# Reordered loads, transpositions and last output tiles in a fused attention and two-MLP kernel

## What was changed

The first block's queries are loaded by ScalarE's queue instead of SyncE's. The third block's keys and queries are loaded ahead of the first block's sinks and of the coefficients. In TensorE's loop the first transposition of block i-1 stands ahead of the scores of block i (of the first `up` tiles, in the last two passes); before, it did so at i = 1 alone. ScalarE does the matching copy of the last block ahead of `head(0)`. The last two `down` tiles of the second MLP are interleaved: banks 0 to 2 of the one, banks 0 to 2 of the other, then bank 3 of both. The last row of the output is copied and stored in two halves, the second by ScalarE's queue.

```diff
             def load_v(i):
...
                 sp.dma_start(v_sb[:, u], heads(here, here + BLK)).then_inc(v_in[u], 16)
+
+            def load_sinks(i):
+                b, t = divmod(i, NT)
+                u = i % VB
                 if t < VB:
+                    sinks = v_t[b, 0:NS, :].rearrange("p (h d) -> p h d", d=VD)[:, :, 0:D]
                     for j in range(2):
-                        sp.dma_start(vp_sb[HB:PART, u, j, :, 0:D], heads(0, NS)[:, :, 0:D]).then_inc(v_in[u], 16)
+                        sp.dma_start(vp_sb[HB:PART, u, j, :, 0:D], sinks).then_inc(v_in[u], 16)
...
-            for j in range(4):
-                dst, src = ((k_sb, k_f), (q_sb, q_f))[j % 2]
-                sp.dma_start(dst[:, 0, HALVES[j // 2]], src[0, :, HALVES[j // 2]]).then_inc(first_in[j], 16)
+            for j in range(2):
+                sp.dma_start(k_sb[:, 0, HALVES[j]], k_f[0, :, HALVES[j]]).then_inc(first_in[2 * j], 16)
             load_qk(1)
             load_v(0)
+            load_qk(2)
+            load_sinks(0)
             sp.dma_start(coef[:, 0:4], coef_a.partition_broadcast(128)).then_inc(coef_in, 16)
             sp.dma_start(coef[:, 4:6], coef_b.partition_broadcast(128)).then_inc(coef_in, 16)
-            load_qk(2)
             n = 0
             for i in range(2, NB):
                 if i + 1 < NB:
                     load_qk(i + 1)
                 load_v(i - 1)
+                load_sinks(i - 1)
...
             for n in range(NC * 4):
                 sp.wait_ge(o_copied[n % 4], n // 4 + 1)
-                sp.dma_start(out[n * 128:(n + 1) * 128, :], out_tile(n)).then_inc(stored[n % 4], 16)
+                cols = slice(0, DM // 2 if n == NC * 4 - 1 else DM)
+                sp.dma_start(out[n * 128:(n + 1) * 128, cols], out_tile(n)[:, cols]).then_inc(stored[n % 4], 16)
...
+            def down2_last_two():
+
+                pe.wait_ge(glo2_done, NTILE - 1)
+                for j in range(3):
+                    down2_bank(NTILE - 2, j)
+                pe.wait_ge(glo2_done, NTILE)
+                for j in range(3):
+                    down2_bank(NTILE - 1, j)
+                down2_bank(NTILE - 2, 3)
+                down2_bank(NTILE - 1, 3)
...
             for i in range(NB + 2):
                 if i == 1:
                     keep_busy(2, O_BANK)
-                    turn_half(0, 0)
+                turn_half(i - 1, 0)
                 if i < NB:
                     for p in pairs(i, 0) + pairs(i, 1):
                         scores(p)
                 else:
                     up(0, 2 * (i - NB))
-                if i != 1:
-                    turn_half(i - 1, 0)
                 weigh_half(i - 2, 1)
...
-            for n in range(2 * NTILE):
+            for n in range(2 * NTILE - 2):
                 if n < NTILE:
                     down1_tile(n)
                 else:
                     down2_tile(n - NTILE)
                 up_any(n + LEAD)
+            down2_last_two()
...
         @block.scalar
         def _(act):
+            for j in range(2):
+                act.dma_start(q_sb[:, 0, HALVES[j]], q_f[0, :, HALVES[j]]).then_inc(first_in[2 * j + 1], 16)
             act.preload_act_table_set("natural_log_exp_and_others")
...
+            copy_half(NB - 1, 0)
             head(0)
-            copy_half(NB - 1, 0)
             invert(0)
...
+                    if c == NC - 1 and j == 3:
+                        nc.scalar.activation(out_tile(j)[:, 0:DM // 2], ps[:, j, 0:DM // 2], ACT.Copy).then_inc(o_copied[j], 1)
+                        nc.scalar.activation(out_tile(j)[:, DM // 2:], ps[:, j, DM // 2:], ACT.Copy).then_inc(half_copied, 1)
+                        act.wait_ge(half_copied, 1)
+                        act.dma_start(out[TOKENS - 128:, DM // 2:], out_tile(j)[:, DM // 2:]).then_inc(half_stored, 16)
+                    else:
+                        nc.scalar.activation(out_tile(j), ps[:, j, :], ACT.Copy).then_inc(o_copied[j], 1)
```

More of the change, by code:

```diff
@@ L167, in sink_attention_two_mlps @@
         stored = [sem(f"stored{i}") for i in range(4)]
+        half_copied = sem("half_copied")
+        half_stored = sem("half_stored")
         block = ctx.enter_context(nc.Block())
@@ L290, in _ @@
                 sp.wait_ge(o_copied[n % 4], n // 4 + 1)
-                sp.dma_start(out[n * 128:(n + 1) * 128, :], out_tile(n)).then_inc(stored[n % 4], 16)
+                cols = slice(0, DM // 2 if n == NC * 4 - 1 else DM)
+                sp.dma_start(out[n * 128:(n + 1) * 128, cols], out_tile(n)[:, cols]).then_inc(stored[n % 4], 16)
             for j in range(4):
                 sp.wait_ge(stored[j], 16 * NC)
+            sp.wait_ge(half_stored, 16)
         @block.gpsimd
@@ L525, in down1_tile, with down2_bank @@
                 last.then_inc(down1, 1)
+            def down2_bank(n, j):
+                c, f = divmod(n, FT)
+                if f == 0:
+                    if c == 0:
+                        pe.wait_ge(y_lo, NC * KT)
+                    else:
+                        pe.wait_ge(o_copied[j], c)
+                g = slice(j * 128, (j + 1) * 128)
+                k = 0
+                for gt, wt in ((g_hi, wo_hi(f)), (g_lo, wo_hi(f)), (g_hi, wo_lo(f))):
+                    last = nc.tensor.matmul(ps[:, j, :], gt[:, n % 2, g], wt,
+                                            start=(f == 0 and k == 0), stop=(f == FT - 1 and k == 2))
+                    k += 1
+                if j == CH // 128 - 1:
+                    last.then_inc(down2, 1)
+                elif f == FT - 1:
+                    last.then_inc(o_bank, 1)
             def down2_tile(n):
@@ L533, in down2_tile @@
                 for j in range(CH // 128):
[L534 to L547, removed]
+                    down2_bank(n, j)
+            def down2_last_two():
[7 more added lines that the diff above has]
+                down2_bank(NTILE - 1, 3)
             pe.wait_ge(idle_ready, 1)
@@ L715, in out_copy @@
                         act.wait_ge(stored[j], 16 * c)
-                    nc.scalar.activation(out_tile(j), ps[:, j, :], ACT.Copy).then_inc(o_copied[j], 1)
+                    if c == NC - 1 and j == 3:
[3 more added lines that the diff above has]
+                        act.dma_start(out[TOKENS - 128:, DM // 2:], out_tile(j)[:, DM // 2:]).then_inc(half_stored, 16)
+                    else:
+                        nc.scalar.activation(out_tile(j), ps[:, j, :], ACT.Copy).then_inc(o_copied[j], 1)
             relu(0)
```

## What the kernel has to compute

```python
scores = scale * np.matmul(q, k.transpose(0, 1, 3, 2))
keep = is_sink | in_window
scores = np.where(keep, scores, -1000000000.0)
a = np.exp(scores - np.max(scores, axis=-1, keepdims=True))
a = a / (np.sum(a, axis=-1, keepdims=True) + 1e-09)
x = np.matmul(a, v)                     # then (1536 tokens, 512)
h = x @ w_in
P = a[0] + a[1] * h + a[2] * h**2 + a[3] * h**3
Q = 1.0 + np.abs(b[0]) * np.abs(h) + np.abs(b[1]) * h**2
x = (P / (Q + 1e-6)) @ w_out
h = np.maximum(x @ w_in_2, 0.0)
out = h * h @ w_out_2
```

## Where the time went without the edit

| | |
|---|---|
| median of 3 runs | 613.65 us (611.55 to 613.76) |
| profiled execution, its own time | 614.05 us |
| span of the profile | 612.3 us |
| granted TensorE clock, mean | 0.994 |
| TensorE busy | 600.3 us (98%) |
| VectorE busy | 390.7 us (64%) |
| ScalarE busy | 305.7 us (50%) |
| GpSimd busy | 147.9 us (24%) |
| HBM read, written | 26.61 MB, 3.15 MB |

### Its profile

One profiled execution on the slowest core, in us unless ns is written; L12 is line 12 of the kernel. 1 busy time (PEld: TensorE's weight loads), 2 busy tenths in 40 slices (PEclk: granted clock), 3 DMA queues, 4 the chain that ended last, 5 costly groups with the idle time before them and its releaser, 6 DMA issues.

```text
span 612.3 us, 10596 instructions
## 1 busy us (share of the span) xinstructions
PE 600.3 (98%) x4220; PEld 496.4 (81%) x4220; DVE 390.7 (64%) x741; ACT 305.7 (50%) x533; POOL 147.9 (24%) x170
## 2 busy tenths in 40 slices
PE   7998999999999999999999999999999999999997
PEld 6877888777888888888888888888888888888886
DVE  4678889999999998879998664444222222222222
ACT  5786875767787777667776341222222222212221
POOL 3777914221000000000004578874000000000000
PEclk9899999999999999999999999999999999999999
DMA  6577521111000000000001233330010000100001
GB/s 216 195 222 230 166 60 52 52 35 52 1 1 1 1 0 2 0 2 0 1 1 35 70 98 92 101 89 0 1 69 1 0 1 0 71 1 0 1 0 69
DMA packets 17185, 30.44 MB, mean 50 GB/s; under 512 B 2544, under 2 KB 3056, under 8 KB 17136
## 3 DMA queue, kind: packets, MB, share of 16 engines
q1 hardware_dynamic: 17136, 29.76, 15.8%
HBM read 26.61 MB, written 3.15 MB: 49 GB/s over the span
## 4 chain that ended last, share of the span: by engine, by line
PE 94%; issue 3%; ACT 2%; SPq 1%; DMA 1%
PE ps L502 43%; PE ps L520 22%; PE ps L542 21%; PE ps L460 3%; PE ps L432 2%; PE ps L400 1%; ACT pt_sb L613 1%; PE ps L469 1%; DMA k_sb<-in_k_f_dram 1%; PE ps L407 0%; ACT p_sb L606 0%; SPq L271 0%; SPq L260 0%; ACT raw L716 0%; SPq L274 0%
## 5 line engine op out<-in xcount | busy, mean ns | idle before, releaser
L502 PE MATMUL ps<-x_hi,wi_hi 128*128 128x512 f32 x384 | 150.2, 391 | 0.0
L502 PE MATMUL ps<-x_hi,wi_lo 128*128 128x512 f32 x384 | 150.0, 391 | 0.0
L502 PE MATMUL ps<-x_lo,wi_hi 128*128 128x512 f32 x384 | 149.4, 389 | 0.0
L865 DVE TENSOR_TENSOR g_lo<-pv,g_hi 128x512 fp32r<-128x512 f32 x48 | 35.3, 735 | 172.0 <-ACT g_hi L705 172.0
L705 ACT ACTIVATE g_hi<-pv 128x512 fp32r<-128x512 f32 x48 | 30.4, 633 | 198.3 <-PE ps L542 190.4
L520 PE MATMUL ps<-g_hi,wo 128*128 128x512 f32 x384 | 127.4, 393 | 0.5
L542 PE MATMUL ps<-wo,g_hi 128*128 128x512 f32 x384 | 126.1, 390 | 0.0
L520 PEld LDWEIGHTS ps<-g_hi,wo 128*128 128x128 f32 x384 | 72.1, 188 | 18.5 <-issue 3.6
L502 PEld LDWEIGHTS ps<-x_lo,wi_hi 128*128 128x128 f32 x384 | 72.5, 189 | 15.3
L502 PEld LDWEIGHTS ps<-x_hi,wi_lo 128*128 128x128 f32 x384 | 72.1, 188 | 15.1
L542 PEld LDWEIGHTS ps<-wo,g_hi 128*128 128x128 f32 x384 | 72.1, 188 | 15.1
(11 more groups left out here) (64 smaller groups left out, 795.1 us busy)
## 6 DMA issues: line engine op xcount, KB each, us to landing
raw<-in_w_in_dram SPq DMA_DIRECT2D x32, 256.0 KB, 3.0
raw<-in_w_out_dram SPq DMA_DIRECT2D x32, 256.0 KB, 2.7
v_sb<-in_v_t_dram SPq DMA_DIRECT2D x12, 264.0 KB
out_dram<-raw SPq DMA_DIRECT2D x12, 256.0 KB, 2.3
k_sb<-in_k_f_dram SPq DMA_DIRECT2D x11, 272.0 KB, 4.9
q_sb<-in_q_f_dram SPq DMA_DIRECT2D x11, 256.0 KB, 5.1
k_sb<-in_k_f_dram SPq DMA_DIRECT2D x2, 136.0 KB, 2.2
q_sb<-in_q_f_dram SPq DMA_DIRECT2D x2, 128.0 KB, 2.7
```

The costliest lines, as they stand in the source:

```text
L502: last = nc.tensor.matmul(ps[:, bank, :], wt[:, f, w], xt[:, d, t], start=(k == 0), stop=(k == 3 * KT - 1))
L865: nc.vector.tensor_tensor(g_lo[:, n % 2, :], pv[:, n % 2, :], fl(g_hi[:, n % 2, :]), ALU.subtract).then_inc(glo2_done, 1)
```

## On the chip

The kernel now needs 1.3% more time.

The changed kernel takes 620.77 us (median; 620.61 to 621.89) beside 613.70 us (611.55 to 614.26) for the kernel before: a ratio of 1.0129, with a 95% interval of 1.0102 to 1.0156. It is slower by some 7 us.

What follows compares the result with a forecast made beforehand. TensorE was taken to set the time, busy 600.3 of 612.3 us. Savings of 0.5 (keys), 1.2 (copy), 1.1 (clock) and 0.1 (end) summed to 2.9 us off 613.65, giving 610.8 us, within 608.3 to 613.4.

Steps and rivals of the forecast that it cites:

- The step that failed: Second transposition of each block: ScalarE's copy would be covered by scores and the other weighing, saving 1.2 of 1.5 us.
- The wait for the keys: Opening: TensorE's 1.1 us wait for the third block's keys would go with an earlier load; 0.5 us counted.
- The clock: 14 to 22 us: a shorter key wait might avoid the clock's fall; half a chance gave 1.3 us, 1.1 counted.
- The price of 2.6 us: 14 to 22 us: cost put on the low clock, the block there lasting 8.7 us instead of some 6.0.
- The end: Behind the last matmul: the first half of the output copy could start its store earlier, at most 0.1 us.
- The strongest way to the slower side: First weighing: late sinks and values idle TensorE, low clock holds another block, some 616.7 us; slower by over 0.5%: 0.05.

## Looking back

### Why the prediction was wrong

**The main cause.** The transposition in front of the scores makes a block one serial loop: transposition, scores, masks, normalisation, the third pair's exponentials, ScalarE's copy, the next transposition. In the changed kernel TensorE waits 9.1 us for that copy, 1.5 us before. Moving the transposition forward alone, with ScalarE's last copy and with the old loads and the old end, took 621.01 us (ratio 1.0156); the changed kernel with these two put back and nothing else took 612.59 us (ratio 0.9999, interval 0.9982 to 1.0015). Moving the copy ahead of the third pair's exponentials, with the transposition left in front, brought the wait to 1.4 us and the time to 615.05 us, 5.7 of the 7 us; what is left stands in the gaps of the last section.

**The step that failed** is the one that said that the copy is covered, since scores and a weighing now stand between a block's two transpositions, and that 1.2 us of the 1.5 us wait are saved. At that place it held: the wait ahead of second transpositions fell from 1.5 to 0.43 us. But both transpositions use the same two PSUM banks in turn, and the scores that were moved away had covered the other copy, between one block's second transposition and the next block's first. The prediction put that copy at nothing. It stands behind six exponentials in ScalarE's program, so it could not come early, and TensorE waited 8.7 us for it at ten first transpositions. A saving of 1.2 us in the sum was a loss of 7.6 us.

**The wait for the keys** (0.5 us counted) did go with the earlier load, but nothing came of it. With loads and end changed and the transposition put back, the second half of the third block's scores started at 13.94 us, beside 14.03 us in the kernel before: another limit, told of in the last section, stood right behind the removed one.

**The clock** (1.1 us counted) did not give the time back. In the profiled executions the fall in 14 to 22 us became smaller (0.85 instead of 0.67), but another, to 0.58, stood in 54 to 62 us, and TensorE was busy 1.3 us longer in all. The price of 2.6 us was itself not borne out. The block of 8.7 us from which it was read also held a stop of TensorE of 0.6 us. And of sixteen executions of the kernel before that were timed with the experiments, the six at a mean clock of 1.000 have a median of 613.49 us and the ten just below it (0.997 to 0.999) one of 613.18 us. That idle time brings the fall is not shown either: with the copy moved forward TensorE was busy for 5.85 of the 8 us from 14 to 22 us, and the clock there was 1.00.

**The end** (0.1 us at most) was set too low, by a small amount: the stretch behind the last matmul became 0.3 us shorter (3.0 us in all three traces with the changed end, 3.3 us in the kernel before and with the transposition alone moved). Loads and end together bring no difference in the whole time that could be measured (0.9999).

**The strongest way to the slower side** was named as late sinks and values at the first weighing. They were not late: the first weighing starts at 10.42 us, beside 10.38 us before. The 616.7 us given for it also lay under the measured time. The prediction did note that the transposition needs ScalarE's exponentials first, but priced that for one block, and not the copy of every block.

### What to carry to other kernels

When a step is moved forward in one engine's program, ask what its old neighbours covered for the step that now comes first: follow its buffer back to the instruction that frees it, and that instruction to what stands ahead of it in its own engine's program. A chain that passes through several engines once per block and returns to its start can set the period of the block, though none of them is busy throughout: here 6.49 us, of which TensorE was busy for 5.67, VectorE for 5.18 and ScalarE for 4.94 us. If a step is to go forward, the step that frees its buffer has to go forward with it; here that brought back 5.7 of the 7 us, and still no gain over the old order.

The Trainium skill, page "Perfetto Trace Analysis", section "Optimization Strategy", says that a gap that repeats on the engine that should be saturated can mean too few buffers for the next tile. The trace agrees: the gap repeats 11 times, and what TensorE waits for is the copy that empties the two PSUM banks. More banks for the transpositions were not tried; in this stage the kernel uses all of its eight.

### What the runs showed of the hardware

The gaps that the profile calls "issue", in which an engine waits for nothing that it shows, stand at fixed places in TensorE's program. Stretches from the start to such a gap, first of the kernel before, then of the kernel with the copy moved forward (busy us and, in brackets, instructions of PE and PEld come first behind the length):

```profile
0.00:29.75 29.75, 25.60 (x595) 22.30 (x596) 16.66 (x93) 18.98 (x41) 15.38 (x37) 0.89 0.66 210
0.00:44.40 44.40, 38.91 (x970) 33.93 (x970) 29.05 (x153) 31.02 (x68) 26.94 (x52) 0.92 0.68 214
0.00:49.50 49.50, 43.26 (x1095) 37.75 (x1096) 32.23 (x166) 34.07 (x73) 31.72 (x59) 0.93 0.68 215
```

```profile
0.00:30.40 30.40, 23.13 (x595) 20.44 (x596) 17.09 (x94) 21.19 (x45) 16.86 (x38) 1.00 0.64 207
0.00:44.30 44.30, 36.11 (x970) 31.94 (x970) 28.99 (x152) 32.16 (x68) 26.80 (x52) 1.00 0.67 214
0.00:50.60 50.60, 40.46 (x1095) 35.77 (x1096) 32.39 (x166) 35.80 (x75) 32.78 (x60) 1.00 0.67 211
```

In both kernels they stand behind matmuls 595, 970 and 1095, steps of 125 matmuls with their 125 weight loads; the changed kernel has gaps at the same three. The stop at 13.94 us with the transposition put back, and that at 14.03 us in the kernel before, stand behind matmul 220, three steps of 125 ahead of 595; so the VectorE named there was not what held them. Although it has shorter blocks, the kernel with the early copy passes these places no sooner than the kernel before, but for 0.03 us at the second (30.44, 44.39 and 50.64 us beside 29.80, 44.42 and 49.55 us).

The times in the traces point to TensorE waiting for its next block of instructions. The profile's queue for instructions moved 0.54 MB in 33 packets of 16 KB, and the 4220 matmuls make 33 full steps of 125. The traces of the five kernels hold 31 stops of this kind in the attention stage, and each ends 1.2 to 1.6 us behind the landing of such a packet: those at 13.94, 14.03 and 30.44 us behind packets that landed at 12.46, 12.58 and 29.05 us. In none of the five does TensorE pass one of these places sooner than 1.2 us behind its packet. Where the packet was there in time there is no stop: in the changed kernel that for matmul 220 landed at 12.43 us, and TensorE came by at 14.4 us. And none of these packets starts before TensorE has passed the place one step earlier; it starts up to 4.8 us behind that and takes 0.9 to 1.9 us. By these times it is a second loop beside that of the block, and with the early copy it took back what the shorter blocks gained.

The Trainium skill, page "Runtime: NRT & Kernel Launch", section "Instruction fetch mechanics", says that each engine's instructions are streamed in blocks of 16 KiB, 256 instructions, and that the cost of crossing into the next is mostly hidden. The size agrees with the packets, and 250 instructions in a step leave room for those that the profile does not count. That it is hidden does not fit this stage: 3.4 us stood open in the kernel before and 8.7 us with the early copy. That the supply of instructions is the cause was not tested by a run of its own, and why the packets start late, and why the longest stop is 0.8 us in the kernel before, 1.7 us in the changed one, 1.9 us with the early copy and 2.0 us with the transposition put back, stays open.
